# Rows to be split are copied in front of the scatter, two expert bounds are read early, and one load and a zero fill are issued later

## The diff under test

In the expert loop GpSimd copies the gathered rows to `xk` before it waits for the quad's result and issues the scatter; the copy to `xres` follows the scatter. TensorE reads two bounds before it waits for weights and rows, and each of the others where its expert begins. On the SyncE queue the load of the dense output weights (2,304 KB) and, with it, the zero fill of the scratch rows of the last chunk come behind the first dense product. Three more warm-up products stand ahead of the first chunk's `from_lanes`.

```diff
-    order += [("router", 0, 0)] + [("gram", 1, i) for i in range(3)] + [("warm", 0, 11)]
+    order += [("router", 0, 0)] + [("gram", 1, i) for i in range(3)] + [("warm", 0, 14)]
...
-        def keep_rows(t, nth, first=False):
+        def keep_rows(t, nth):
 
             pool.wait_ge(x_in, 16 * nth)
-            if first:
-                nc.gpsimd.tensor_copy(xk[:], xg[:, 0:DM]).then_inc(xk_ready, 1)
+            nc.gpsimd.tensor_copy(xk[:], xg[:, 0:DM]).then_inc(xk_ready, 1)
             nc.gpsimd.tensor_copy(xres[:, bass.ds(t, 1), :].rearrange("p o d -> p (o d)"), xg[:]).then_inc(x_kept, 1)
-            if not first:
-                nc.gpsimd.tensor_copy(xk[:], xg[:, 0:DM]).then_inc(xk_ready, 1)
...
         n = quads_before_last(pool)
+        landed = pool.alloc_register("landed")
+        pool.reg_mov(landed, 16)
         with pool.Fori(0, n) as j:
             pool.wait_ge(scattered, 16 * j + 16)
             nc.gpsimd.tensor_copy(idx_s[:], ids[:, bass.ds(j, 1)]).then_inc(idx_ready, 1)
+
+            pool.wait_ge(ring_ready, 4 * j + 8)
+            pool.wait_ge(x_in, 16 * j + 48)
+            copied()
+            nc.gpsimd.tensor_copy(xk[:], xg[:, 0:DM]).then_inc(xk_ready, 1)
             pool.wait_ge(ey_used, j + 2)
-            copied()
+            pool.reg_add(landed, landed, 16)
             nc.gpsimd.indirect_dma_start(
                 out[:, :], bass.IndirectOffsetOnAxis(ap=idx_s[:, 0:1], axis=0), yv, None,
                 bounds_check=last_token, oob_is_err=False).then_inc(scattered, 16)
-            pool.wait_ge(ring_ready, 4 * j + 8)
-            keep_rows(j + 2, j + 3)
+            nc.gpsimd.tensor_copy(xres[:, bass.ds(j + 2, 1), :].rearrange("p o d -> p (o d)"), xg[:]).then_inc(x_kept, 1)
+            pool.wait_ge(xk_ready, j + 3)
+            pool.wait_ge(x_kept, j + 3)
             gather(j + 3)
...
         sp.dma_start(wv[:], wv_d.rearrange("(a p) f -> p a f", p=P)).then_inc(w_in, 16)
-        sp.dma_start(wo[:, :, 0:DM], wo_d.rearrange("(a p) f -> p a f", p=P)).then_inc(wo_in, 16)
         sp.wait_ge(dt_ready, 1)
         load_kn(1)
+
+        sp.wait_ge(gate_done, 1)
+        sp.dma_start(wo[:, :, 0:DM], wo_d.rearrange("(a p) f -> p a f", p=P)).then_inc(wo_in, 16)
 
         sp.wait_ge(blank, 1)
         for t in range(NT - TT, NT):
...
         pe.wait_ge(bounds_ready, 1)
+        early_ends = [bound(pe, e) for e in range(2)]
         pe.wait_ge(w_in_e[0], 32)
         pe.wait_ge(xu_ready, 1)
-        ends_of = [bound(pe, e) for e in range(E)]
         first_layer(0)
         start = 0
-        for e, end in enumerate(ends_of):
+        for e in range(E):
             ws = e % WS
+            end = early_ends[e] if e < len(early_ends) else bound(pe, e)
             with pe.Fori(start, end - 1) as u:
```

More of the change, by code:

```diff
@@ L531, in _ @@
             bounds_check=last_free, oob_is_err=False).then_inc(x_in, 16)
-        keep_rows(0, 1, True)
+        keep_rows(0, 1)
         pool.wait_ge(xu_ready, 1)
@@ L551, in _ @@
                 bounds_check=last_token, oob_is_err=False).then_inc(scattered, 16)
-            pool.wait_ge(ring_ready, 4 * j + 8)
-            keep_rows(j + 2, j + 3)
+            nc.gpsimd.tensor_copy(xres[:, bass.ds(j + 2, 1), :].rearrange("p o d -> p (o d)"), xg[:]).then_inc(x_kept, 1)
+            pool.wait_ge(xk_ready, j + 3)
+            pool.wait_ge(x_kept, j + 3)
             gather(j + 3)
         nc.gpsimd.tensor_copy(idx_l[:], ids[:, bass.ds(n, 1)]).then_inc(idx_ready, 1)
[L557 to L560, removed]
         copied()
         pool.wait_ge(ey_used, n + 2)
-        pool.reg_add(landed, landed, 32)
+        pool.reg_add(landed, landed, 16)
         pool.wait_ge(yb_moved, 1)
```

## The computation

```python
for t in range(S):                      # attention
    kt, vt, bt = (k_n[:, :, t], v[:, :, t], beta[:, :, t, None])
    y[:, :, t] = np.einsum('bhd,bhde->bhe', q[:, :, t], state)
    v_old = np.einsum('bhde,bhd->bhe', state, kt)
    state = state + bt[:, :, :, None] * np.einsum('bhd,bhe->bhde', kt, vt - v_old)
...
gate = 1.0 / (1.0 + np.exp(-(x @ w_gate)))   # dense layer
x = (gate * (x @ w_val)) @ w_out
...
do_compute = x @ w_skip > 0                  # experts
xc = x[do_compute]
e_idx = np.argmax(xc @ w_gate, axis=1)
y[mask] = gate_w[mask, None] * (np.maximum(xc[mask] @ w1[e], 0.0) @ w2[e])
out[do_compute] = xc + y
```

## Baseline

| | value |
|---|---|
| median of the runs | 910.26 us |
| profiled execution, own time | 911.93 us |
| profiled execution, span | 910.2 us |
| mean granted TensorE clock | 0.991 |
| PE busy | 877.5 us, 96% |
| DVE busy | 569.9 us, 63% |
| ACT busy | 213.1 us, 23% |
| POOL busy | 109.8 us, 12% |
| first-layer matmuls (L1305), 24 to a unit | 1248 |
| granted clock from 38 to 62 us | 0.93 |
| granted clock from 740 to 760 us | 0.83 |

### Its profile

How to read it: one execution, slowest core, us unless ns; L and a number is a source line. 1 busy time by engine, 2 the same in 40 slices (tenths; PEclk the granted TensorE clock), 3 DMA queues, 4 the chain that set the end, 5 groups by cost and what they waited for, 6 DMA issues and landing times.

```text
span 910.2 us, 30071 instructions
## 1 busy us (share of the span) xinstructions
PE 877.5 (96%) x13278; PEld 571.6 (63%) x13278; DVE 569.9 (63%) x1440; ACT 213.1 (23%) x559; POOL 109.8 (12%) x149
## 2 busy tenths in 40 slices
PE   6979999999999999999999999999999979999995
PEld 6855665566566566656665666566555546777773
DVE  8968767858867886775776576722411326666662
ACT  3211210120131022102110211121011105666663
POOL 3010010011010110011001101000100132323331
PEclk9999999999999999999999999999999999999998
DMA  9940004001300320051006000100390011474410
GB/s 344 368 156 4 29 20 157 11 18 29 147 29 1 131 73 2 1 157 47 2 1 182 21 2 1 54 2 1 80 388 1 18 53 32 177 293 185 173 32 28
DMA packets 21840, 78.60 MB, mean 86 GB/s; under 512 B 3864, under 2 KB 12085, under 8 KB 18800
## 3 DMA queue, kind: packets, MB, share of 16 engines
q1 hardware_dynamic: 12016, 61.96, 18.9%
q10 hardware_dynamic: 7056, 9.65, 3.0%
q0 software_dynamic: 2672, 5.55, 2.0%
HBM read 64.49 MB, written 12.84 MB: 85 GB/s over the span
## 4 chain that ended last, share of the span: by engine, by line
PE 88%; DVE 6%; issue 2%; POOL 1%; ACT 1%; DMA 1%; DVEq 0%; SPq 0%; POOLq 0%; ACTq 0%
PE ps L1261 21%; PE ps L1248 21%; PE ps L1237 21%; PE ps L1313 6%; PE ps L1305 6%; PE ps L1148 3%; PE ps L1084 2%; PE ps L1162 2%; PE ps L1177 2%; DVE ring L861 1%; PE ps L1190 1%; PE ps L1118 1%; PE ps L1130 1%; DVE arena L717 1%; DVE arena L715 1%
## 5 line engine op out<-in xcount | busy, mean ns | idle before, releaser
L1237 PE MATMUL ps<-xT,shared 128*128 128x384 f32 x576 | 204.1, 490 | 0.7 <-ACT xT L989 0.7
L1248 PE MATMUL ps<-xT,shared 128*128 128x384 f32 x576 | 204.5, 491 | 0.0
L1261 PE MATMUL ps<-wo,prod 128*128 128x393 f32 x576 | 198.2, 497 | 0.0
L781 DVE TENSOR_TENSOR prod<-sig,ps 128x384 f32<-128x384 f32 x96 | 53.1, 553 | 163.7 <-PE ps L1248 163.2
L1261 PEld LDWEIGHTS ps<-wo,prod 128*128 128x128 f32 x576 | 107.2, 189 | 75.8 <-issue 0.6
L1237 PEld LDWEIGHTS ps<-xT,shared 128*128 128x128 f32 x576 | 107.3, 190 | 72.4 <-issue 0.8
L1248 PEld LDWEIGHTS ps<-xT,shared 128*128 128x128 f32 x576 | 107.0, 190 | 70.2
L994 ACT ACTIVATE sig<-ps 128x384 f32<-128x384 f32 x96 | 47.1, 491 | 279.7 <-PE ps L1237 279.7
L1305 PE MATMUL ps<-arena,xuT 128*32 128x256 f32 x1248 | 80.0, 389 | 5.9 <-issue 5.1
L717 DVE TENSOR_TENSOR arena<-arena 128x30 f32<-128x30 f32 (+14 forms) x240 | 79.7, 332 | 8.2
L715 DVE TENSOR_TENSOR arena<-arena 128x30 f32<-128x30 f32 (+14 forms) x240 | 79.3, 330 | 6.4
(11 more groups left out here) (182 smaller groups left out, 679.5 us busy)
## 6 DMA issues: line engine op xcount, KB each, us to landing
arena<-in_moe_w SPq DMA_DIRECT2D x16, 1536.0 KB, 10.2
arena<-in_kq SPq DMA_DIRECT2D x7, 1536.0 KB, 8.9
x_scratch<-x ACTq DMA_DIRECT2D x24, 196.5 KB, 4.2
arena<-in_kn SPq DMA_DIRECT2D x8, 576.0 KB, 4.3
shared<-in_v SPq DMA_DIRECT2D x8, 576.0 KB, 10.0
arena<-in_kr SPq DMA_DIRECT2D x8, 576.0 KB, 5.9
out<-x ACTq DMA_DIRECT2D x24, 192.0 KB, 4.3
prod<-in_turned_moe_w_out SPq DMA_DIRECT2D x2, 1152.0 KB, 9.6
```

Of the source, the lines that this page charges most:

```text
L781: nc.vector.tensor_tensor(prod[:, f, :], sig[:, f % 2, :], ps_m[3 - f % 2][:, 0:CT], ALU.mult)\
L1237: last = nc.tensor.matmul(ps_m[f % 2][:, 0:CT], wg[:, a, f * P:(f + 1) * P], xT[:, a, :], start=(a == 0), stop=(a == KT - 1))
L1248: last = nc.tensor.matmul(ps_m[3 - f % 2][:, 0:CT], wv[:, a, f * P:(f + 1) * P], xT[:, a, :], start=(a == 0), stop=(a == KT - 1))
L1261: last = nc.tensor.matmul(ps_m[t][:, 0:XW], prod[:, a, t * P:(t + 1) * P], wo[:, a, :], start=(a == 0), stop=(a == NF - 1))
```

## Timing with the edit

Faster: a run takes 1.1% less time than it did.

The changed kernel takes 901.16 us (median of four runs, 900.65 to 903.77) where the kernel before took 910.82 us (four runs, 909.95 to 913.77). The ratio is 0.9893, with a 95% interval of 0.9874 to 0.9912: 9.7 us less, between 8.0 and 11.5. The profiled execution took 903.77 us, with a span of 902.0 us, the longest of the four; the other three have spans of 898.9 to 899.9 us. The traces of the two profiled executions therefore have 8.2 us to explain (910.2 to 902.0).

The account below looks back on a forecast made before the run. The prediction took three things to bound the kernel: TensorE's pause in the scan, bound reads at the expert stage's start, and VectorE's wait for copied rows. Gains of 2.3 + 1.4 + 4 = 7.7 us gave 902.6 us, range 897.5 to 907.5.

Parts of the forecast that it names:

- The pause in the scan: First chunk's scan: TensorE's 2.69 us pause, read as instructions late behind bulk transfers, goes; 2.3 us of it counted as gain.
- Warm-up steps are free: Before the first chunk's solved triangle: three added warm-up products fall into TensorE's wait for it and cost nothing.
- The start of the expert stage: Ahead of the first expert product: with two bounds read early, about 4 us of pause and 1.3 us of slow product go.
- Six reads between experts: Expert loop: six bounds read between experts, where TensorE has no slack, cost 6 x 0.65 = 3.9 us.
- the net of the bound reads: Expert stage: savings at its start less the cost of six reads between experts, a gain of 1.4 us.
- The copy ahead of the scatter: Expert loop: VectorE's wait for rows goes, 0.7 us in about eleven quads, 7.9 us; half taken, 4 us.
- The other side: Between experts a lone read drains TensorE's pipeline, 2 us six times; scan pause only moves; about 913 us; slower: chance 0.06.

## Review

### Why the time fell, and where the prediction was right and wrong

**Main cause.** The largest part of the 9.7 us comes from the start of the expert stage. TensorE no longer reads eight bounds into registers between the arrival of the first rows and its first product. With two of the reads moved ahead of the wait for the rows, six between the experts and nothing else changed, the kernel took 905.61 us where the kernel before took 911.17 beside it: 6.9 us less by the ratio (4.4 to 9.4), 5.6 by the medians. In the profiled executions of before and after, the idle time of 5.11 us in front of the first expert product is gone, and the first two units (of 32 rows each) run at the full clock (granted clock from 745 to 755 us 1.00, before 0.65): from the start of the first to that of the third unit it is 4.98 us where it was 6.93. All five traced kernels with early reads agree (4.97 to 5.07 us), and so do the three with the reads behind the wait (6.93 to 8.14 us). Pause and slow units together are 7.1 us of the 8.2 by which the profiled execution got shorter.

**Two parts meet in the expert loop.** Each alone, the moved bound reads gave 6.9 us, the copy ahead of the scatter 2.9 us and the later load and fill with the warm-up steps 2.3 us, 12.1 us in all against 9.7 measured; the intervals are too wide to show by the times that the parts do not add up. The traces show it. From the third to the last expert unit the moved reads alone cost 0.77 us (140.45 us against 139.68) and the copy order alone saves 3.80 us (135.88 us), a sum of -3.03; together they gave -1.15 (138.53 us). The difference of 1.9 us is the reads' cost coming out: while VectorE waits for the copied rows, a late TensorE loses little, and without that wait it pays. Beside the earlier copy the six reads cost 2.65 us (138.53 against 135.88 us; two more traces of the changed kernel with small edits have 138.62 and 138.63 us). With all eight reads early these units took 136.90 us, one pause included that made a unit 1.1 us longer (3.96 us where the copy order alone had 2.87), which leaves about the 135.88 us without late reads.

**Point by point.** The forecast was 902.6 us, 7.7 us less than the 910.26 us before, and 901.16 us came out, 9.7 us less. The direction was right and so, in the main, were the mechanisms; the sizes of two terms were not. In the profiled executions the terms come to 7.1 us for the start of the expert stage (forecast 5.3), -2.65 us for the reads between experts (forecast -3.9), 3.8 us for the copy (forecast 4) and nothing for the scan (forecast 2.3).

- *The pause in the scan.* The forecast had TensorE, in the attention scan ahead of the first dense product, break off for 2.69 us because its instructions came late behind bulk transfers, and counted 2.3 us back. The mechanism is borne out: putting the zero fill back alone brought the pause back, 2.20 us, and in six traces TensorE went on 1.2 to 1.4 us after the end of a packet of 16,384 bytes on the queue that the profile calls "instruction", which came later where the fill was early. The size is near: 2.3 us (1.1 to 3.5) with load, fill and warm-up steps moved alone, 2.5 us between the means of the scan's length and 1.5 us between those of the start of the first dense product. But the pause shrank to 0.98 us in the changed kernel's profiled execution and did not go, and that execution lost the gain again: its first dense product ran mostly at a granted clock of 0.50 and took 1.7 us longer. The same happened with the bound reads moved alone (3.86 us), where the load and the fill were early, so the later load and fill are not needed for it, and six of eight profiled kernels were spared; what sets the clock down there stays open. The Trainium skill (Runtime: NRT & Kernel Launch, section Instruction fetch mechanics) says that the sequencer drives its own DMA queue to fetch the next block of instructions; the packets on the "instruction" queue agree with it.
- *Warm-up steps are free.* Not certain. In the changed kernel they ended 0.37 us before their product; with load, fill and warm-up steps moved alone they ran 3.4 us past the point at which VectorE's result was ready. By the times, fourteen steps or eleven made no difference (900.79 us with eleven).
- *The start of the expert stage, 4 us of the pause and 1.3 us of the slow first product.* Under-sized: 5.2 and 1.95 us. I had charged two reads to the new start and forgotten that the second unit was slow too (2.15 us before, 1.50 after). Even eight early reads delay nothing: 5.76 us from the list turn to the first product, against 5.69. I take it that the sequencer does them while the engine still has products queued; no view shows the reads themselves. The Trainium skill (Advanced Engine Details and Errata, section Sequencer Loop) says that other engine instructions can be read and queued while a control instruction executes; the reads that vanish behind queued products fit that picture.
- *Six reads between experts, 3.9 us.* Over-sized: 0.77 us with the reads moved alone and 2.65 us beside the earlier copy. The price of a read was nearly right where it shows: each of the six switches of the changed kernel takes 3.22 to 3.50 us where an ordinary unit takes 2.76, 3.3 us in all. But I took TensorE to have no slack, although the next paragraph of my own forecast had it lose time to the rows. So the net of the bound reads, forecast at 1.4 us, was 6.9 us alone and 4.5 us by the traces of the changed kernel (7.1 less 2.65).
- *The copy ahead of the scatter, 4 us.* Right: 3.8 us in the loop and 2.9 us (1.1 to 4.7) by the times, with the change made alone. The forecast had measured 7.9 us from one slow quad and taken half of it. Nothing in its rows says half, so the good fit of 4 us is partly luck: the quad of 11.66 us was not typical, since the 49 steps before the change average 2.85 us, and four of them make 11.4.
- *The other side, a lone read that drains TensorE's pipeline and costs 2 us.* It did not happen: the longest switch is 3.50 us, 0.74 more than a unit.

### What to carry to other kernels

A register read that needs only early data belongs in front of the wait for late data: placed there, while products are still queued, eight of them cost nothing here, and behind the wait they cost 5.1 us and a slow start behind the pause. When a fix removes a wait in a loop, ask what that wait was hiding; two changes to one loop are priced together, not apart. A transfer that nobody needs yet can still cost time by its company: with 0.6 MB of zero fill issued in front of a stage of many small products, TensorE paused there for 1.1 to 2.7 us, with no semaphore between the two, where it paused for 0 to 1.0 us without. When an engine pauses inside one line with no releaser, look for packets on the "instruction" queue just before it goes on.

### What the runs showed of the hardware

- TensorE paused with no releaser inside one product of the scan: for 2.69, 2.21, 1.11 and 2.20 us in the four kernels with an early zero fill, and for 0.98, 0.34, 0 and 0 us in the four without. Where it paused, it went on 1.2 to 1.4 us after the end of a packet of 16,384 bytes on the "instruction" queue. With all bounds early a like pause of 0.76 us came inside an expert's second layer and ended 1.6 us after such a packet (784.04 to 785.50 us); two expert weight loads were issued during that packet, at 784.68 and 785.05 us.
- One bound read costs TensorE about 0.65 us in a row of eight (5.11 / 8) and about 0.55 us alone between experts (3.3 / 6), where no wait hides it. Eight in a row behind queued products added 0.07 us to the way to the first product (5.76 against 5.69).
- GpSimd's copy of the rows to `xk` took 0.50 to 0.52 us on average at its old places, and 0.69 us on average (0.73 in the quad shown) at its new one, where it starts under VectorE's result, which reads `yb` and `xres` together. The Trainium skill (SBUF — State Buffer, section SBUF: two separate sides) says that a VectorE operation with two SBUF inputs and a GpSimd operation that reads SBUF take turns on a shared port pair, each for its whole length. The trace agrees in part: the copy is longer, but only 0.36 us of it lie behind the end of VectorE's result (759.27 to 759.63 us), less than the 0.50 us of a copy alone.
